# Pooled attention with two MLPs: softmax probabilities transposed in 32x32 blocks by VectorE instead of by TensorE

## The diff under test

The probabilities no longer pass through TensorE: VectorE transposes them in blocks of 32x32 from SBUF to SBUF, after the 72 keys of a head have been padded to 96 columns, and the entry `turn` and its copy by ScalarE are gone. For this the scores lie otherwise: partition = pair of heads (4) times token within a block of 32, free axis = group of 32 tokens, odd or even head, key; so a step has 32 score matmuls of 64 rows and 32 columns each. The product contracts over at most 32 keys at a time: three chunks (32, 32, 8) accumulate in PSUM, in tiles of 32 rows and 64 columns, each pair of heads in a bank of its own. Scores use two sets of two banks in turn, two steps' scores stand together in the order, and the first tile's products are made in two halves of 256 tokens. V is padded and laid out by chunk on the host, its reduction has three parts a batch instead of four, and a GpSimd memset clears the pad columns once.

```diff
+BLK = 32
+KPAD = 3 * BLK
+GROUPS = P // BLK
...
-ATTENDS = [(n * P, n * P + P) for n in range(SUB)] + [(t * TB, t * TB + TB) for t in range(1, NT)]
+ATTENDS = [(0, HALF), (HALF, TB)] + [(t * TB, t * TB + TB) for t in range(1, NT)]
...
-        ("vred", 0, 0), ("score", 0), ("vred", 0, 1), ("norm", 0), ("score", 1), ("turn", 0), ("vred", 0, 2),
-        ("vred", 0, 3), ("norm", 1), ("high", 0), ("low", 0), ("attend", 0), ("turn", 1), ("attend", 1), ("score", 2),
-        ("high", 1), ("low", 1), ("norm", 2), ("high", 2)]
+        ("vred", 0, 0), ("score", 0), ("score", 1), ("norm", 0), ("norm", 1), ("vred", 0, 1), ("vred", 0, 2),
+        ("high", 0), ("low", 0), ("attend", 0), ("high", 1), ("low", 1), ("high", 2)]
...
+    after_l1 = [[("score", 2), ("score", 3), ("high", 3), ("norm", 2)], [("high", 4), ("norm", 3)], [("high", 5)],
+                [("high", 6)], [("attend", 1)], [("high", 7)]]
...
-        after_l1 = [step(a), [], step(a + 1), [], step(a + 2), []]
-        after_l2 = [step(a + 3), [], [("attend", SUB + t)], []]
+        after_l1 = [[("score", a), ("score", a + 1), ("norm", a)], [("norm", a + 1)], [],
+                    [("score", a + 2), ("score", a + 3), ("norm", a + 2)], [("norm", a + 3)], []]
+        after_l2 = [[], [("attend", t + 2)], [], []]
+        if t == 0:
+            after_l2 = [[], [], [("attend", t + 2)], []]
...
-            [("x", [P, 2, KC1, TB], F32R), ("probs_t", [KEYS, 2 * SUB, H, D], F32)],
+        (x, turned), x2_raw, x2 = overlay(
+            [("x", [P, 2, KC1, TB], F32R), ("turned", [P, SUB * GROUPS, 2, 3, BLK], F32)],
...
+            ("v_pooled", [P, 2, 3, 2, D], F32), ("probs", [P, 2, GROUPS * 2, KPAD], F32),
...
-        scores = psum[:, 4:6, 0:4 * KEYS]
-        probs_ps = psum[0:KEYS, 6:8, :]
+        def scores_of(n):
+            return psum[:, 4 + n % 2 * 2:6 + n % 2 * 2, 0:GROUPS * KEYS].rearrange("p o (g k) -> p o g k", k=KEYS)
...
+            return [(psum[:, 4 + pr, 0:hi - lo], slice(lo % TB, lo % TB + hi - lo), PAIRS * n + pr + 1)
...
             def score(n):
                 pe.wait_ge(q_in[n % QSLOTS], 16 * (n // QSLOTS) + 16)
-                pe.wait_ge(k_reduced, PAIRS * parts_of(n)[-1][2] + PAIRS)
-                if n > 0:
-                    pe.wait_ge(shifted, n)
-                if n >= 9:
-                    pe.wait_ge(x_ready, products_until((n - 5) // SUB))
-                for pr in range(PAIRS):
-                    for odd in range(2):
-                        half = slice(odd * D, (odd + 1) * D)
-                        for row, rows, b in parts_of(n):
-                            mm = pe.matmul(psum[row:row + rows, 4 + odd, pr * KEYS:(pr + 1) * KEYS],
-                                           q_t[half, n % QSLOTS, pr, row:row + rows], k_pooled[half, b % 2, pr, :],
-                                           start=True, stop=True)
+                pe.wait_ge(k_reduced, PAIRS * ((n * P + P - 1) // S) + PAIRS)
+                if n >= 2:
+                    pe.wait_ge(shifted, n - 1)
+                    wait_x(pe, product_of(n) - 1)
+                for g in range(GROUPS):
+                    b = (n * P + g * BLK) // S
+                    for pr in range(PAIRS):
+                        for odd in range(2):
+                            half = slice(odd * D, (odd + 1) * D)
+                            mm = pe.matmul(scores_of(n)[pr * BLK:(pr + 1) * BLK, odd, g, :],
+                                           q_t[half, n % QSLOTS, pr, g * BLK:(g + 1) * BLK],
+                                           k_pooled[half, b % 2, pr, :], start=True, stop=True)
                 mm.then_inc(scored, 1)
-            def turn(n):
-                pe.wait_ge(probs_ready, n + 1)
-                if n > 0:
-                    pe.wait_ge(probs_t_ready, n)
-                if n >= 8:
-                    pe.wait_ge(x_ready, products_until((n - 4) // SUB))
-                for s in range(H):
-                    for part in range(2):
-                        rows = slice(part * D, (part + 1) * D)
-                        mm = pe.transpose(psum[0:KEYS, 6 + part, s * D:(s + 1) * D],
-                                          probs[rows, n % 2, s, :], ident[rows, rows])
-                mm.then_inc(probs_turned, 1)
...
             def attend(n):
                 lo, hi = ATTENDS[n]
-                pe.wait_ge(probs_t_ready, hi // P)
-                pe.wait_ge(v_reduced, 4 * batches_of(lo, hi)[-1][2] + 4)
-                if n < SUB:
-                    bank = BANK_OF_X[n]
-                    if X_AFTER[n] > 0:
-                        pe.wait_ge(drained[bank], X_AFTER[n])
-                else:
-                    pe.wait_ge(shifted, min(hi // P + 1, STEPS))
+                pe.wait_ge(turned_ready, hi // P)
+                pe.wait_ge(v_reduced, 3 * batches_of(lo, hi)[-1][2] + 3)
+                pe.wait_ge(shifted, hi // P)
+                wait_x(pe, n - 1)
                 first = lo - lo % TB
-                for ps, prs, cols, _ in x_parts(n):
-                    for i, pr in enumerate(range(prs.start, prs.stop)):
+                for start, stop, b in batches_of(lo, hi):
+                    for c in range(3):
+                        keys = min(BLK, KEYS - c * BLK)
                         for odd in range(2):
-                            h = 2 * pr + odd
-                            for start, stop, b in batches_of(lo, hi):
-                                mm = pe.matmul(ps[odd * D:(odd + 1) * D, i, start - lo:stop - lo],
-                                               v_pooled[:, b % 2, h, :],
-                                               probs_t[:, (start - first) // D:(stop - first) // D, slot_of(h), :],
-                                               start=True, stop=True)
-                    mm.then_inc(attended, 1)
+                            for pr in range(PAIRS):
+                                rows = slice(pr * BLK, pr * BLK + keys)
+                                mm = pe.matmul(psum[odd * D:(odd + 1) * D, 4 + pr, start - lo:stop - lo],
+                                               v_pooled[rows, b % 2, c, odd, :],
+                                               turned[rows, (start - first) // BLK:(stop - first) // BLK, odd, c, :],
+                                               start=c == 0, stop=c == 2)
+                                if stop == hi and c == 2 and odd == 1:
+                                    mm.then_inc(attended, 1)
...
-            def copy_probs(n):
-                act.wait_ge(probs_turned, n + 1)
-                if n >= SUB:
-                    act.wait_ge(attended, n - SUB + 1 if n < 2 * SUB else products_until(n // SUB - 1))
-                nc.scalar.activation(probs_t[:, n % SUB * 2:n % SUB * 2 + 2].rearrange("p a h n -> p a (h n)"),
-                                     probs_ps, ACT.Copy).then_inc(probs_t_ready, 1)
...
             def row_shift(n):
                 dve.wait_ge(scored, n + 1)
-                nc.vector.tensor_reduce(row_max[:].rearrange("p (a h) -> p a h", a=2),
-                                        scores.rearrange("p a (h k) -> p a h k", k=KEYS),
-                                        AX.X, ALU.max).then_inc(softmax_step, 1)
+                highest = row_max[:, n % 2].rearrange("p (o g) -> p o g", o=2)
+                nc.vector.tensor_reduce(highest, scores_of(n), AX.X, ALU.max).then_inc(max_step, 1)
                 if n >= 2:
-                    dve.wait_ge(probs_turned, n - 1)
-                dve.wait_ge(softmax_step, 4 * n + 1)
+                    dve.wait_ge(turned_ready, n - 1)
+                dve.wait_ge(max_step, n + 1)
                 nc.vector.tensor_tensor(
-                    probs[:, n % 2].rearrange("p (a h) k -> p a h k", a=2),
-                    scores.rearrange("p a (h k) -> p a h k", k=KEYS),
-                    row_max[:].rearrange("p (a h) -> p a h", a=2).unsqueeze(3).to_broadcast([P, 2, 4, KEYS]),
-                    ALU.subtract).then_inc(shifted, 1)
+                    probs[:, n % 2, :, 0:KEYS].rearrange("p (g o) k -> p o g k", o=2), scores_of(n),
+                    highest.unsqueeze(3).to_broadcast([P, 2, GROUPS, KEYS]), ALU.subtract).then_inc(shifted, 1)
 
             def normalize(n):
-                part = probs[:, n % 2]
+                part = probs[:, n % 2, :, 0:KEYS]
                 dve.wait_ge(exp_done, n + 1)
                 nc.vector.tensor_reduce(row_sum[:], part, AX.X, ALU.add).then_inc(softmax_step, 1)
-                dve.wait_ge(softmax_step, 4 * n + 2)
+                dve.wait_ge(softmax_step, 4 * n + 1)
 
                 nc.vector.tensor_scalar(row_eps[:], row_sum[:], 1e-9, float(POOL), ALU.add, ALU.mult)\
                     .then_inc(softmax_step, 1)
+                dve.wait_ge(softmax_step, 4 * n + 2)
+                nc.vector.reciprocal(row_inv[:], row_eps[:]).then_inc(softmax_step, 1)
                 dve.wait_ge(softmax_step, 4 * n + 3)
```

(82 more changed lines are left out.)

61 lines of the change are left out of this document (19 added, 42 removed).

## The program it belongs to

```python
# q, k, v: batch 8, heads 8, sequence 576, head width 64, float32
k_p = k.reshape(B, H, 72, 8, 64).mean(axis=3)      # 72 pooled keys a batch
v_p = v.reshape(B, H, 72, 8, 64).mean(axis=3)
scores = scale * q @ k_p.T
attn = exp(scores - max(scores)); attn = attn / (sum(attn) + 1e-9)
x = attn @ v_p                                     # -> (4608, 512)
h = max(x @ w1, x @ w2, x @ w3)                    # (4608, 768)
x = h @ w_out                                      # (4608, 512)
h = x @ w_in                                       # (4608, 2048)
out = (h - tanh(h)) @ w_out2                       # (4608, 512)
```

## Baseline

| what | value |
|---|---|
| time, median of 3 runs | 1506.88 us (1503.76 to 1507.02) |
| profiled execution, its own time | 1505.33 us |
| span of the profiled execution | 1503.5 us |
| granted TensorE clock, mean | 0.999 of full speed |
| TensorE (PE) busy | 1479.4 us, 98% |
| VectorE (DVE) busy | 887.8 us, 59% |
| ScalarE (ACT) busy | 542.3 us, 36% |
| chain that ended last: PE, DVE, ACT, DMA | 94%, 3%, 1%, 1% |
| of the chain: L546, L560 (first MLP) | 28%, 10% |
| of the chain: L486, L500, L528 (scores, turns, products) | 2%, 1%, 2% |

### Profiler output for the unedited kernel

How to read it: one execution, slowest core, us unless ns; L and a number is a source line. 1 busy time by engine, 2 the same in 40 slices (tenths; PEclk the granted TensorE clock), 3 DMA queues, 4 the chain that set the end, 5 groups by cost and what they waited for, 6 DMA issues and landing times.

```text
span 1503.5 us, 19684 instructions
## 1 busy us (share of the span) xinstructions
PE 1479.4 (98%) x7784; PEld 1221.2 (81%) x7784; DVE 887.8 (59%) x1432; ACT 542.3 (36%) x920; POOL 24.7 (2%) x25
## 2 busy tenths in 40 slices
PE   5999999999999999999999999999999999999999
PEld 4988888888888787878888888888887888888887
DVE  6755353534444443334776776767666676766666
ACT  3432222222222222233544444444443444444433
POOL 1500000000000000000000000000000000000000
PEclk9999999999999999999999999999999999999999
DMA  9312120301111100042201010000101000010000
GB/s 310 118 55 73 34 86 29 92 28 60 60 57 48 37 29 15 15 164 74 84 1 57 1 56 1 28 28 0 56 0 58 0 28 29 0 57 1 28 1 28
DMA packets 33694, 72.43 MB, mean 48 GB/s; under 512 B 3152, under 2 KB 3152, under 8 KB 33616
## 3 DMA queue, kind: packets, MB, share of 16 engines
q1 hardware_dynamic: 33616, 71.32, 14.5%
HBM read 52.43 MB, written 18.87 MB: 47 GB/s over the span
## 4 chain that ended last, share of the span: by engine, by line
PE 94%; DVE 3%; DMA 1%; ACT 1%; issue 0%; SPq 0%; DVEq 0%; ACTq 0%
PE psum L546 28%; PE psum L605 25%; PE psum L588 25%; PE psum L560 10%; PE psum L528 2%; PE psum L486 2%; PE psum L500 1%; DMA v_first<-in_v 0%; DVE v_pooled L790 0%; DMA v_raw<-in_v 0%; DVE k_pooled L777 0%; DVE g L885 0%; DMA k_first<-in_k 0%; DVE poly L896 0%; DVE poly L900 0%
## 5 line engine op out<-in xcount | busy, mean ns | idle before, releaser
L546 PE MATMUL psum<-x,w 128*128 128x512 f32 (+1 forms) x2160 | 455.7, 372 | 0.5 <-DVE best L838 0.5
L546 PEld LDWEIGHTS psum<-x,w 128*128 128x128 f32 x2160 | 377.3, 190 | 69.4 <-DVE best L838 0.7
L605 PE MATMUL psum<-w_out_s,g 128*128 128x512 f32 x1728 | 415.5, 390 | 2.3 <-issue 1.4
L605 PEld LDWEIGHTS psum<-w_out_s,g 128*128 128x128 f32 x1728 | 324.3, 188 | 70.6 <-issue 1.8
L724 ACT ACTIVATE u_sq<-psum 128x512 f32<-128x512 f32 x144 | 86.1, 598 | 427.6 <-PE psum L588 427.6
L896 DVE SCALAR_TENSOR_TENSOR poly<-poly,u_sq 128x512 f32<-128x512 f32 x144 | 99.7, 692 | 237.5 <-ACT poly L732 237.5
L588 PE MATMUL psum<-x_odd,w_in_s 128*128 128x512 f32 x960 | 230.0, 390 | 0.0
L588 PEld LDWEIGHTS psum<-x_odd,w_in_s 128*128 128x128 f32 x960 | 180.3, 188 | 37.3
L588 PE MATMUL psum<-x_even,w_in_s 128*128 128x512 f32 x768 | 184.5, 390 | 0.0
L588 PEld LDWEIGHTS psum<-x_even,w_in_s 128*128 128x128 f32 x768 | 144.2, 188 | 29.9
L560 PE MATMUL psum<-h,w_mid_s 128*128 128x512 f32 x648 | 153.3, 393 | 0.0
(11 more groups left out here) (48 smaller groups left out, 768.9 us busy)
## 6 DMA issues: line engine op xcount, KB each, us to landing
q_t<-in_q SPq DMA_DIRECT2D x36, 256.0 KB, 2.8
x_scratch<-x_stage SPq DMA_DIRECT2D x36, 256.0 KB, 2.0
out<-out_stage SPq DMA_DIRECT2D x36, 256.0 KB, 2.1
k_raw<-in_k SPq DMA_DIRECT2D x28, 288.0 KB, 3.0
v_raw<-in_v SPq DMA_DIRECT2D x28, 288.0 KB
x_raw_odd<-x_scratch SPq DMA_DIRECT2D x5, 1024.0 KB, 5.0
w_raw<-in_w SPq DMA_DIRECT2D x6, 768.0 KB, 13.1
x_raw_even<-x_scratch SPq DMA_DIRECT2D x4, 1024.0 KB, 5.1
```

Of the source, the lines that this page charges most:

```text
L546: mm = pe.matmul(psum[:, bank, 0:hi - lo], w123[:, m, ws, n, c, :], x[:, xs, c, lo:hi], start=(c == 0 and ws + xs == 0), stop=(c == KC1 - ...
L605: mm = pe.matmul(psum[:, j, :], g[:, m % 4, gs, j * P:(j + 1) * P], w_out_s[:, m, ws, :], start=(m == 0 and gs + ws == 0), stop=(m == MC2 ...
```

## Expected

The prediction took TensorE to bound the kernel, busy for all 379.00 us from 241 to 620 us. Its terms, -17 + 14 - 6 - 3 = -12 us, gave 1495 us, range 1478 to 1516 us.

## Timing with the edit

Faster: a run takes 2.5% less time than it did.

The kernel after takes 1469.55 us (median of 4 runs, 1468.54 to 1470.91), beside 1505.8 us for the kernel before on the same chip. The ratio is 0.9754, with a 95% interval of 0.9735 to 0.9773: 36 us less, where 12 us less had been forecast (1495 us, range 1478 to 1516). The direction was right, the size was not.

The account below looks back on a forecast made before the run.

Parts of the forecast that it names:

- The transposes, 17 us less: Attention on TensorE: removing 16 transposes a step, 0.47 us each step, all on the path, saves 17 us over 36 steps.
- The scores, 14 us more: Score matmuls on TensorE: 64 records a step at 21 ns take 1.3 us, adding 14 us over all steps.
- The products, 6 us less: Product of probabilities and V on TensorE: 3.0 us a tile instead of 3.67 us, 6 us less over nine tiles.
- The way to a slower kernel: Products: at most two 32-row tiles overlap, 11 us each, 66 us more, ending near 1565 us; chance of slower 0.17.
- The start, 3 us less: Kernel start: no trip through PSUM between normalizing and first product, but two steps done before it; 3 us saved.
- VectorE's transposes hide: VectorE: the added transpose of 768 columns a step, estimated at 1.0 us, fits in its gaps and costs no time.

## Looking back

### Why the prediction was wrong

What bounds the kernel was named rightly: TensorE is busy for all of the seven tiles from 1 to 7 in both kernels, and with its removed transposes put back as extra work that nothing reads the kernel after took 1491.93 us, 22 us more. The main cause of the measured 36 us is TensorE's time for attention in the first stage: over those seven tiles 13.76 us of transposes are gone, the scores take 3.57 us less, the products 5.73 us less, and the first MLP's own matmuls, interrupted less often, 3.30 us less, together 26.36 us. Another 6.4 us came ahead of them. The forecast went wrong at one term above all: the scores, put at 14 us more, took about 6 us less.

**The transposes, 17 us less: right.** The 16 of a step took 0.47 to 0.57 us, 13.76 us in seven tiles. VectorE's transposes take 978 ns, where 1.0 us had been estimated.

**The scores, 14 us more: wrong, and the largest error.** The prediction took 21 ns, the time of a record in tiles of 64x64, for the rate at which records can be issued, and multiplied it by the 64 records of the new step. Measured were 12.5 ns, so 0.80 us a step, less than the old ordinary step's 1.00 us. At these rates 36 steps take 28.6 us against the old 32 x 1.00 + 4 x 0.66 = 34.6 us: 6 us less instead of 14 us more, 20 us of the 25 us by which the forecast missed. (The prediction counted 28 wide old steps and 8 at batch ends; there are 32 and 4, and with them its own rates give 12 us more instead of 14, so the rate is what failed.) It had noted that at 15 ns the scores would cost nothing, and chose the other row. The step that was skipped is to ask, of two rows with different times per record, which of their sizes the time follows; the old wide records, 63 ns for 72 columns, had said already that something costly goes with width. With nothing changed but 64x64 tiles for the scores, the kernel before took 1501.85 us, by its ratio 6.8 us less (0.9955, 0.9941 to 0.997).

The Trainium skill, "TensorE: Matmul & The Clock Gate", section "LDWEIGHTS (loading the stationary operand)", says that a weight load takes its time by the number of its columns and not of its rows. The runs agree in the direction: 63 ns, 21 ns and 12.5 ns a record for 128, 64 and 32 stationary columns. The time doesn't go in proportion, since 128 columns take three times as long as 64. How much of it is the columns and how much the number of tiles side by side, which changes with them (two, four, eight), no run separated. A fixed time per matmul fits the new tiles as well: two records, so 25 ns, with 36 and with 72 columns streaming. So the cause of the 12.5 ns stays open; the 12.5 ns themselves are measured.

**The products, 6 us less: right.** 24 full-length matmuls over eight tiles were put at 3.0 us and took 2.76 to 2.98 us. The old product took 3.66 us; over seven tiles the products took 5.73 us less.

**The way to a slower kernel (at most two row tiles overlap, a product takes 11 us): it didn't happen, but only thanks to the order of the loops.** With the three key chunks of one tile next to each other a product took 8.97 us and the kernel 1526.38 us; with a tile's score matmuls next to each other, 1522.3 us. Both are slower than the kernel before. The diff's loops go round all eight tiles before they return to one, and the gain depends on it. The prediction reckoned with overlap as a property of tiles and didn't look at the order in which they stand; that the order was the good one is, as far as its argument goes, luck.

**Interruptions of the MLP: not counted.** The first MLP's matmuls are the same in number and took 3.30 us less in seven tiles, because the scores of two steps stand together: two interruptions less a tile, 14 in all, 0.24 us each. With each step's scores apart again the seven tiles took 3.5 us more, and the kernel 1478.88 us. A switch of the tile size has a price in another place too: the 16 transposes of a step take 0.57 us with scores in smaller tiles behind them, and 0.47 us with scores in tiles as wide as their own. The Trainium skill, "TensorEngine Tiling (Array Packing)", section "Key Properties", has it that a change of the tiling mode drains TensorE. These rows agree in that a change costs 0.1 us; the draining itself no trace shows.

**The start, 3 us less: wrong.** Three microseconds were forecast because the probabilities no longer pass through PSUM ahead of the first product. The first MLP starts at 28.01 us in one trace of the kernel after and at 26.90 us in another, beside 27.12 us before: nothing was saved there. VectorE waits longer for V ahead of the first scores' maximum (4.54 and 3.07 us, 1.29 us before) and then does two steps. Tile 1 starts 6.4 us earlier all the same: between the two points 2.9 us of transposes, 1.0 us of scores and 1.3 us of products are gone, and TensorE's waits shrank from 3.3 us (2.9 us of them for normalized probabilities that it was to transpose) to 1.1 us. With V's first reductions moved behind the first scores, and two of them to GpSimd, the kernel took 1466.51 us, 2.9 us less than the kernel after beside it.

**"VectorE's transposes hide": right for the seven tiles, not for the first.** Made twice they cost nothing from tile 1 on, and 12.6 us ahead of it, for 7.8 us of work: TensorE waits 6.5 us longer, starts 1.4 us later, and runs below the full clock behind the waits, which costs about 4.3 us. In the first tile the MLP's blocks are half as long (4.4 us instead of 8.3 us), and the same softmax has to fit between them. An average over a stretch (VectorE 44% busy from 241 to 620 us before) says nothing of another.

### What to carry to other kernels

A time per record is not an issue rate until a run with other sizes has shown it; before it is multiplied, ask whether it follows the streamed columns, the stationary columns or the count. Small tiles of TensorE paid here when the order of the matmuls went round all tiles, and cost more than they brought when it didn't. Work put on an engine "with room" has to be checked against the tightest stretch, at the start above all, and an engine that waits there for a load should do first what is already there.

### What the runs showed of the hardware that was not expected

- A score record in float32 costs 60 to 63 ns with 128 stationary columns, 18 to 21 ns with 64 and about 12 ns with 32, almost whatever streams (36 or 72 columns). The number of tiles in turn goes up with it (two, four, eight), so the share of each is open.
- Matmuls in one tile, one after another, hold up those of idle tiles: the same 96 records of a product took 8.97 us by tile and 2.78 us round all tiles. Whether the tile or its place in PSUM is what they share wasn't tested.
- Long rows of very short records can run dry. With 256 score records in a row instead of 128, TensorE stopped 17 times for "issue", 29.7 us in all and up to 3.7 us at a time, with nothing of the kernel to wait for; with 160 records in a row (16 transposes ahead of each step's scores) it stopped four times, 2.6 us in all. With 128 in a row it didn't stop in one trace of the kernel after and did so twice in another, 1.3 us in all and ahead of tile 1. That it is the supply of instructions is argued from this, not shown.
- A wait of TensorE can cost more than its length. With VectorE's transposes made twice, 48 matmuls behind a wait of 3.06 us took 8.66 us instead of 6.0 us, while the granted clock averaged 0.65 from 53 to 62 us.
